# Token copies and token turns moved ahead in their engines' order, theta's load two steps later, and one more second layer tile turned on TensorE

## The edit

Tile 0 of x2 joins tiles 4 and 8 in being transposed on TensorE, in step 17, and its store and reload are dropped. Theta's load is issued after the weight load of step 16 instead of 14, its high part is copied in step 15 instead of 14 and its low part in step 16 instead of 15. In ScalarE's order `tok_high` stands before `w_high` and not at the end of the step; in VectorE's order `tok_turn` stands before `hidden_low` and not behind it.

```diff
--- before.py
+++ after.py
@@ -275,7 +275,7 @@
 
     def by_trip(t):
 
-        return t < TT and t not in (CT, 2 * CT)
+        return t < TT and t % CT != 0
 
     def trips_before(t):
 
@@ -452,7 +452,7 @@
             def trip_x2(s):
 
                 c, q = s // FT, s % FT // BODY
-                if c == 1 and s % BODY == 1:
+                if c == 1 and s % BODY == 1 and q >= 1:
                     store_x2(q)
                     reload_x2(q)
                 if c == 2 and s % BODY == 3 and q < CT - 1:
@@ -466,7 +466,7 @@
                 if s == 5:
                     place_means(6)
                     place_means(7)
-                if s == 12:
+                if s == 14:
                     sp.wait_ge(pv_done, N_GROUPS)
                     sp.dma_start(th_raw[:, :, :], theta_v).then_inc(theta_in, 16)
 
@@ -656,7 +656,7 @@
                     block_means(3, 1, steps)
                 if r == 0 and i > CT and i - CT - 1 < ST:
                     z_low(i - CT - 1)
-                if s == FT - 1:
+                if s == FT:
 
                     pool.wait_ge(th_hi, 1)
                     pool.tensor_tensor(th[:, 1], th_raw[:, :, :], th[:, 0].bitcast(F32), ALU.subtract).then_inc(th_lo, 1)
@@ -819,7 +819,7 @@
                     exponent(beside(s))
                 if s >= 2:
                     w_high(s + 2, (s + 2) % 4)
-                if s == FT - 2:
+                if s == FT - 1:
                     act.wait_ge(theta_in, 16)
                     act.activation(th[:, 0], th_raw[:, :, :], ACT.Copy).then_inc(th_hi, 1)
 
@@ -864,14 +864,14 @@
                     reload_ln(i + CT)
                 if tok_step(s - 1) is not None:
                     save_tok(*tok_step(s - 1))
+                if tok_step(s) is not None:
+                    tok_high(*tok_step(s))
                 if s + 2 < STEPS:
                     w_high(s + 2, (s + 2) % 4)
                 if r == 0 and i > CT and i - CT - 1 < ST:
                     z_high(i - CT - 1)
                 if r == 3:
                     trig(i - CT)
-                if tok_step(s) is not None:
-                    tok_high(*tok_step(s))
 
             def uT_high(m):
                 act.wait_ge(u_turned, m + 1)
@@ -1175,8 +1175,8 @@
                 c, i, r = s // FT, s // BODY, s % BODY
                 hidden(s, 0)
                 hidden(s, 1)
-                if s == 2 * FT + 1:
-                    x2_turn(CT)
+                if r == 1 and not by_trip(i - CT):
+                    x2_turn(i - CT)
                 project(s - 1, 0)
                 project(s - 1, 1)
                 if r == 2:
@@ -1536,9 +1536,10 @@
                     xT_low(i + CT, i - CT * c, c + 1)
                 if r == 3:
                     reduce_angle(i - CT)
+                if tok_step(s) is not None:
+                    tok_turn(*tok_step(s))
                 hidden_low(s)
                 if tok_step(s) is not None:
-                    tok_turn(*tok_step(s))
                     tok_low(*tok_step(s))
                 if r == 0 and c == 1:
                     ln_moments(i + CT)
```

## What the kernel has to compute

```python
# x: (2, 768, 512), from the attention over q, k, v
xn = (x - mu) / np.sqrt(var + 1e-06) * g_ln
x2 = x + np.maximum(xn @ w_ch1, 0.0) @ w_ch2          # w_ch1 512x2048, w_ch2 2048x512
theta = x2 @ w_theta                                   # 512x512
zr, zi = x2 * np.cos(theta), x2 * np.sin(theta)
y = einsum('ts,bsd->btd', w_tok_r, zr) + einsum('ts,bsd->btd', w_tok_i, zi)   # 768x768 each
u = x2 + y
out = u + np.maximum(u @ w_ch, 0.0)
```

## Where the time went without the edit

| what | value |
|---|---|
| time, median of 3 | 524.5 us (517.35, 524.5, 524.74) |
| profiled execution | 521.49 us, span 519.7 us, granted clock 0.997 |
| TensorE matmul | 506.5 us busy, 97% |
| VectorE | 254.8 us, 49% |
| GpSimd | 221.2 us, 43% |
| ScalarE | 202.6 us, 39% |
| DMA share, 275 to 325 us | 0.96 |

### Profiler output for the unedited kernel

The page is one execution under the profiler, slowest core; times in us unless marked ns, Lnnn a source line. Parts: engine busy times, 40 slices in busy tenths (PEclk is TensorE's granted clock), DMA queues, the critical chain, the costliest instruction groups (busy, mean ns, idle before and its releaser), DMA issues.

```text
span 519.7 us, 9072 instructions
## 1 busy us (share of the span) xinstructions
PE 506.5 (97%) x3428; PEld 412.3 (79%) x3428; DVE 254.8 (49%) x611; ACT 202.6 (39%) x394; POOL 221.2 (43%) x186
## 2 busy tenths in 40 slices
PE   7998999999999999999999999999999999999997
PEld 6777877777778788878777888788888888788886
DVE  3788734436352444545456666573436541832223
ACT  1778554455445235352535455453322120500000
POOL 3115552832345748584848587664504111000000
PEclk9899999999999999999999999999999999999999
DMA  9977979442223454353456999997647755776661
GB/s 175 180 170 157 214 141 232 77 130 82 80 84 128 130 148 140 104 141 102 141 135 144 284 277 297 250 295 272 256 106 227 195 173 158 226 251 202 191 209 45
DMA packets 189059, 90.30 MB, mean 174 GB/s; under 512 B 148120, under 2 KB 172952, under 8 KB 187288
## 3 DMA queue, kind: packets, MB, share of 16 engines
q1 hardware_dynamic: 174754, 75.28, 56.9%
q10 hardware_dynamic: 13462, 11.82, 7.4%
q0 software_dynamic: 800, 2.62, 1.3%
HBM read 70.12 MB, written 19.14 MB: 172 GB/s over the span
## 4 chain that ended last, share of the span: by engine, by line
PE 80%; DVE 7%; DMA 6%; issue 2%; SPq 2%; ACTq 1%; ACT 1%; POOL 1%; POOLq 0%; DVEq 0%
PE bank L915 69%; PE bank L989 3%; PE bank L1025 3%; DMA ln_sq<-ln_split 2%; PE bank L1004 2%; DMA tokT<-tok_split 1%; DMA qk_nat<-in_q 1%; ACTq L852 1%; DVE x L1481 1%; PE bank L952 1%; DVE turn_r L1436 1%; PE bank L921 1%; SPq L381 1%; DVE hs L1501 1%; DMA w_raw<-in_moe_w_ch 1%
## 5 line engine op out<-in xcount | busy, mean ns | idle before, releaser
L915 PE MATMUL bank<-w2s,hs 128*128 128x512 f32 x576 | 144.2, 396 | 1.7 <-DVE hs L1501 1.7
L915 PE MATMUL bank<-xT,w1s 128*128 128x512 f32 (+1 forms) x588 | 139.4, 383 | 0.0
L915 PEld LDWEIGHTS bank<-w2s,hs 128*128 128x128 f32 x576 | 105.8, 188 | 25.6 <-DVE hs L1501 3.6
L915 PEld LDWEIGHTS bank<-xT,w1s 128*128 128x128 f32 x588 | 106.6, 188 | 20.9 <-DVE xT L1415 0.2
L613 POOL TENSOR_TENSOR w1s<-w_raw,w1s 128x512 fp32r<-128x512 f32 x47 | 62.7, 1334 | 113.2 <-ACT w2s L745 113.1
L915 PE MATMUL bank<-zs,tokT 128*128 128x512 f32 x432 | 100.7, 390 | 0.2 <-DMA tokT<-tok_split 0.2
L915 PEld LDWEIGHTS bank<-zs,tokT 128*128 128x128 f32 x432 | 80.8, 188 | 18.1 <-DMA tokT<-tok_split 1.0
L615 POOL TENSOR_TENSOR w2s<-w_raw,w2s 128x512 fp32r<-128x512 f32 x48 | 68.9, 1436 | 0.0
L1501 DVE SCALAR_TENSOR_TENSOR hs<-bank,hs 128x512 fp32r<-128x512 f32 x48 | 33.0, 688 | 72.2 <-ACT hs L798 72.2
L798 ACT ACTIVATE hs<-bank 128x512 fp32r<-128x512 f32 x48 | 28.6, 595 | 60.0 <-PE bank L915 60.0
L669 POOL DMA_DIRECT2D out<-y_out x10 | 5.8, 578 | 96.8 <-DVE y_out L1552 96.8
(11 more groups left out here) (118 smaller groups left out, 538.1 us busy)
## 6 DMA issues: line engine op xcount, KB each, us to landing
w_raw<-in_moe_w_ch SPq DMA_DIRECT2D x96, 256.0 KB, 3.3
tokT<-tok_split SPq DMA_DIRECT2D x12, 1536.0 KB, 7.2
tok_split<-tokT ACTq DMA_DIRECT2D x12, 768.0 KB, 5.1
u_split<-u SPq DMA_DIRECT2D x11, 256.0 KB, 2.2
u_sq<-u_split SPq DMA_DIRECT2D x44, 64.0 KB, 2.4
vwin<-in_v SPq DMA_DIRECT2D x15, 176.0 KB
x_split<-x SPq DMA_DIRECT2D x10, 256.0 KB, 3.4
x_sq<-x_split SPq DMA_DIRECT2D x40, 64.0 KB, 3.8
```

Source lines behind the costliest of these rows:

```text
L915: mm = pe.matmul(dst, lhs(a), rhs(b), start=first and i == 0, stop=last and i == 2)
```

## On the chip

Change in run time: +0.73%.

The changed kernel took 522.3 us (median of 22 executions, 518.82 to 526.49). The kernel before took 518.17 us in 22 executions (515.71 to 524.74) beside it. The ratio is 1.0073, with a 95% interval of 1.0051 to 1.0095. The median of 524.5 us that the prediction started from came from three executions and was high. That 522.3 us lies only 1 us from the forecast 523.3 us is luck for this reason: the forecast was of a gain, and it started 6 us too high.

A forecast was written before the change was run, and what follows sets the result against it. TensorE was taken to bound the kernel, waiting 2.9 us in all between 170 and 380 us. The sum was 524.5 - 1.2 (x2T wait) + 0 (tile 0's transposes) = 523.3 us, range 517.0 to 526.0 us.

The forecast's parts named there:

- 1.2 us to be gained: TensorE's single wait for x2T between 170 and 380 us, 1.18 us in the profile, was to go through the token reordering.
- theta's move: Theta's later split still finishes well ahead of the first theta matmul; the weight load no longer delayed cost TensorE no wait.
- The token step: ScalarE's token copy ahead of its weight split starts x2's chain over 2 us earlier, more than the 1.18 us to win.
- the way to the other side: Token turn on VectorE waits for its load; six of twelve token steps hold TensorE 1 us each, about 529 us.
- the extra tile on TensorE: Four transposes of x2 tile 0, 0.60 us per such group, come just ahead of matmuls that waited 0.70 us; charged nothing.

The follow-up runs named there:

- the first four experiments: On one chip against the kernel before: that kernel unchanged (1.0015), tokens alone reordered (1.0032), tile 0 alone (1.0001), theta's load and split alone later (1.0048).
- the next four: On a second chip against the kernel before: all but theta's move (1.0022), all but the tokens (1.0044), whole change again (1.0039), theta's move alone again (1.0054).
- the last: On a third chip: theta's split alone one step later, its load in the old place, against the kernel before; 520.56 us, ratio 1.0019.

## Review

### Why the prediction was wrong

It forecast 1.2 us to be gained; the kernel lost 0.73% (1.0051 to 1.0095), about 3.8 us, and when the whole change was measured again, 0.39% (1.0013 to 1.0065), about 2.0 us. Its range held the time because it was wide and started from a median that was 6 us high; the step from before to after went the other way.

**The main cause is theta's move, which the prediction took for free.** With theta's load and split (the copy of its high part and the subtraction for its low part) later and nothing else changed, the kernel came out at 1.0048 and, measured again, 1.0054 times the time before; with the extra tile beside it, at 1.0044. With the whole change except theta's move it was 1.0022, an interval that includes 1.000 (0.9991 to 1.0053). The kernel before against itself was 1.0015 (0.9984 to 1.0046). The ratios alone do not part the whole change (1.0039 the second time) from the one without theta's move (1.0022); the weight lies on theta's move alone, slower twice, and with the tile, slower once. The executions whose mean granted clock rounds to 1.000 say the same:

| kernel | executions | mean us |
|---|---|---|
| before, beside the first four experiments | 22 | 518.4 |
| before, beside the next four, and beside the last | 18 and 8 | 518.2 and 518.6 |
| before, measured as an experiment of its own | 5 | 519.3 |
| tile 0 alone | 6 | 518.3 |
| tile 0 and tokens (all but theta's move) | 5 | 519.0 |
| theta's split alone, load as before | 6 | 519.2 |
| tokens alone | 5 | 519.9 |
| whole change, first and second time | 9 and 8 | 520.3 and 520.9 |
| theta's move alone, first and second time | 5 and 5 | 520.7 and 520.9 |
| tile 0 and theta's move | 7 | 521.4 |

Every kernel that has theta's whole move lies at 520.3 us or more, and every one without it at 519.9 or less. The gap is 0.4 us at its narrowest, while the same kernel before gave 518.2 to 519.3, so it is the order of all the rows and not one pair that speaks.

Among these executions the whole change, the first time, is 1.9 us above the kernel before beside the first four experiments (520.3 against 518.4). The rest of the first 3.8 us may be chance, which is not shown: 8 of the 22 executions of the changed kernel had a mean granted clock of 0.993, against 4 of 35 at 0.993 or less in the kernel before beside the first four experiments. In the traces with a mean clock of 0.997 or less it is low between 13 and 26 us (0.61 to 0.87), where the change does nothing.

**The step that failed there** is the sentence that theta's split finishes well ahead of the first theta matmul, which set its cost at nothing. It does finish ahead (180.51 us, for a matmul at 186.10). But it was asked only when its result was needed, not what else it runs against. Where it stood before, all but the last 0.66 us of the 4.62 us subtraction on GpSimd fell in a stretch of 6.84 us in which VectorE stood idle (168.05 to 174.89 us, in the first trace of the kernel before, that of its page):

```profile
170.93 4.62 POOL L662 TENSOR_TENSOR th<-th_raw,th 128x2048 fp32r<-128x2048 f32 x1
...
174.89 2.73 DVE L1481 SCALAR_TENSOR_TENSOR x<-bank,rstd,x 128x512 f32<-128x512 f32 x4 [6.84 <-PE bank L915]
```

One step later it lies under VectorE's layer norm centring of a later tile. In a second trace of the kernel before the centring takes 0.75 us:

```profile
175.38 1.27 POOL L615 TENSOR_TENSOR w2s<-w_raw,w2s 128x512 fp32r<-128x512 f32 x1
...
177.68 0.75 DVE L1362 SCALAR_TENSOR_TENSOR ln_a<-x,ln_mv,g_row 128x512 f32<-128x512 f32 x1
```

In the trace of the changed kernel it takes 2.48 us:

```profile
175.89 4.62 POOL L662 TENSOR_TENSOR th<-th_raw,th 128x2048 fp32r<-128x2048 f32 x1
...
177.05 0.68 DVE L1501 SCALAR_TENSOR_TENSOR hs<-bank,hs 128x512 fp32r<-128x512 f32 x1
177.65 0.68 DVE L1350 BATCH_NORM_STATS2 ln_stats<-x 128x6 f32<-128x512 f32 x1
...
178.59 2.48 DVE L1362 SCALAR_TENSOR_TENSOR ln_a<-x,ln_mv,g_row 128x512 f32<-128x512 f32 x1
```

The centring ends at 181.07, 0.56 us after GpSimd's subtraction ends (175.89 + 4.62 = 180.51); in all six traces with the later split this distance is 0.54 to 0.56 us, so it was held until GpSimd was done. The two operations ahead of it, under the same subtraction, were not held (0.68 us each); they have at most one tile input in SBUF, the centring has two (x and g_row). The Trainium skill, "SBUF — State Buffer", section "SBUF: two separate sides", states this: a VectorE operation with two SBUF inputs and a GpSimd operation that reads SBUF contend for a shared pair of ports, and the one that starts first keeps it for its whole instruction while the other is blocked. By that rule the trace agrees, with the end 0.54 to 0.56 us behind GpSimd's.

What follows from the late centring is a chain. Its tile goes to DRAM and back and is turned by VectorE at 3.87 us behind the start of the first theta group (the twelve matmuls of theta = x2 @ w_theta for the first tile of x2; 3.04 us in the second trace of before). So the angle reduction behind it on VectorE starts 0.8 us later (5.87 against 5.05 us). There it meets GpSimd's weight split and one of its operations takes 1.42 in place of 0.69 us. The hidden tile's low part, which comes next, starts at 10.54 in place of 8.99 us, and TensorE, which had no wait there before, waits. Before, in its second trace:

```profile
192.14 0.69 DVE L1436 SCALAR_TENSOR_TENSOR turn_r<-turn_k,turn_r 128x512 f32<-128x512 f32 x1
...
194.19 0.68 DVE L1501 SCALAR_TENSOR_TENSOR hs<-bank,hs 128x512 fp32r<-128x512 f32 x1
```

After:

```profile
193.46 1.28 POOL L613 TENSOR_TENSOR w1s<-w_raw,w1s 128x512 fp32r<-128x512 f32 x1 [3.19 <-ACT w2s L745]
193.87 1.42 DVE L1436 SCALAR_TENSOR_TENSOR turn_r<-turn_k,turn_r 128x512 f32<-128x512 f32 x1
...
196.64 0.68 DVE L1501 SCALAR_TENSOR_TENSOR hs<-bank,hs 128x512 fp32r<-128x512 f32 x1
...
197.37 0.50 PE L915 MATMUL bank<-w2s,hs 128*128 128x512 f32 x1 [0.23 <-DVE hs L1501]
```

The time from the first to the second theta group is 25.05 to 25.08 us in all six traces that have the later split (theta's move alone twice, with the tile, the whole change twice, the split alone) and 24.48 in all five that have not. This chain is shown, and it costs 0.6 us, of which the row of the wait shows 0.23 us as idle. **The other 2 us or so of theta's move are not found.** In the two traces of theta's move alone no stretch from one group to the next behind the second is longer than in before by 0.1 us (groups five to nine 93.00 and 92.97 us, in before 94.45 and 93.70). From the first group to the end they take 331.4 and 330.9 us, no longer than the two traces of before (333.1 and 331.5), and their spans are 519.6 and 516.9 us against 519.7 and 516.7. So what this kernel lost in its measured times lies in executions that were not traced, and no trace ties it to the move. The second of them came from the fastest execution of its kernel. The later split alone was 1.0019 (0.9980 to 1.0059), which would let the moved load carry the rest, but the interval also lets the split carry it all. The later load alone was not run. How theta's move costs more than 0.6 us stays open.

**The token step failed too.** The prediction said that with ScalarE's token copy ahead of its weight split the chain to x2's transpose (x2T), which the theta matmuls need, starts over 2 us earlier, and TensorE's 1.18 us wait for it goes. Where the tokens were reordered alone, that wait was 0.23 us. That this is the reordering's doing is not shown, since in the seven traces with the old order the wait goes from nothing (twice) over 0.17, 0.39, 1.10 and 1.18 to 1.83 us. And on VectorE the turn, now ahead of the hidden tile's low part, waited 7.99 us for its load, and TensorE waited 1.23 us for the low part. This is the way to the other side that the prediction named: a token turn that holds up the hidden tile while it waits for its load. It had put it at 1 us in each of six steps, and the traces show it once, in one step: 1.23, 1.42 and 1.73 us in three of the four traces with the reordered tokens. The fourth, the first of the whole change, kept the wait for x2T instead (1.05 us), behind a weight split that waited for its own load. From the fifth to the ninth theta group the four traces with reordered tokens take 95.09 us on average, and the seven without 94.12: a loss of 1.0 us in place of a gain of 1.2. The ranges overlap (94.48 to 95.55 and 92.97 to 95.32). The timing of the tokens alone, 1.0032 (1.0002 to 1.0063), has the same sign. The two halves of the step, the order on ScalarE and the order on VectorE, were not run apart.

**What was right**: the extra tile on TensorE was put at nothing, and no cost of it shows; its four transposes fill a wait of 0.70 us that stood there (with this tile alone changed the ratio was 1.0001, 0.9971 to 1.0031, and it took 31.42 us from the last layer norm transpose of the first 16 steps to the first theta group, with and without it). The size of the gain that was hoped for was taken from one execution: the wait of 1.18 us was 0.39 us in another execution of the same kernel.

### What to carry to other kernels

When a long operation is moved on an engine that is far from busy, ask not only whether its result still comes in time, but which operations of the neighbour it now covers: 4.6 us on GpSimd held a 0.75 us VectorE operation for 2.5 us, two hops from TensorE. Work that waits for a DMA is safer behind work that TensorE needs in an engine's order than ahead of it: here the turn ahead of the hidden tile handed one late load to TensorE, for 1.2 to 1.7 us in three traces of four. And take a second trace of the kernel before, before a wait of one microsecond is counted as a gain.

### What the runs showed of the hardware that was not expected

- The same GpSimd subtraction takes 4.61 to 4.62 us wherever it lies. It is the VectorE operation with two SBUF inputs, started under it, that is held: 2.46 to 2.48 us in place of 0.75, in every one of the six traces with the later split. In the trace of the changed kernel two other VectorE operations under it kept their 0.68 us.
- Executions of one kernel differ by up to 9 us (515.71 to 524.74), and a part comes from the start. The mean granted clock of an execution was between 0.990 and 1.000. In the trace of theta's move alone at 0.990 the granted clock was 0.61 between 13 and 26 us, and the last layer norm transpose of the first 16 steps stood at 156.86 us; in a trace of before at 1.000 it was 1.00 there and the transpose stood at 153.78, though up to 150 us the two programs are the same.
- One load of the token weights was late in three of the four traces with the tokens turned early: its turn, which waited for it 7.99, 8.50 and 6.98 us, began 21.5 to 22.0 us behind the start of the sixth theta group. It began at 18.6 us in the fourth, where it waited 5.01 us, and at 18.0 us in the first trace of before, where it came later in VectorE's order and waited 0.19 us. Part of this is that the load was also issued late: the last of its four pieces at 16.67 us behind that group with the tokens alone reordered, at 14.63 us in the second trace of before. Why is open.
